# Reordering ScalarE, GpSimd and TensorE work between the two expert layers, and the last head's sum in other PSUM banks

**Profile.** How to read it: one execution, slowest core, us unless ns; L and a number is a source line. 1 busy time by engine, 2 the same in 40 slices (tenths; PEclk the granted TensorE clock), 3 DMA queues, 4 the chain that set the end, 5 groups by cost and what they waited for, 6 DMA issues and landing times.

```text
span 930.3 us, 16761 instructions
## 1 busy us (share of the span) xinstructions
PE 841.4 (90%) x4655; PEld 706.8 (76%) x4656; DVE 535.6 (58%) x978; ACT 374.3 (40%) x630; POOL 568.4 (61%) x383
## 2 busy tenths in 40 slices
PE   4899999999994599999999999999945799999994
PEld 4688888888883488888888888888733578888883
DVE  5888888888885545554454444554417344445551
ACT  2877878778783321321111201111444023443110
POOL 7576675766712788965434434445880887998474
PEclk9999999999997699999999999999967799999998
DMA  7643535344696666854434334345681766676422
GB/s 162 169 116 89 135 104 129 94 136 131 267 413 225 189 231 233 259 182 169 135 119 152 130 130 135 136 135 167 194 271 69 164 211 193 227 242 205 127 99 104
DMA packets 78354, 157.63 MB, mean 169 GB/s; under 512 B 27892, under 2 KB 28660, under 8 KB 75638
## 3 DMA queue, kind: packets, MB, share of 16 engines
q1 hardware_dynamic: 44886, 68.13, 23.9%
q10 hardware_dynamic: 26624, 67.12, 22.4%
q0 software_dynamic: 6816, 22.04, 7.3%
HBM read 107.92 MB, written 49.33 MB: 169 GB/s over the span
## 4 chain that ended last, share of the span: by engine, by line
PE 76%; POOL 9%; issue 5%; DVE 4%; ACT 2%; DMA 2%; ACTq 0%; SPq 0%; POOLq 0%; DVEq 0%
PE banks L1484 15%; PE banks L1486 15%; PE banks L1485 15%; PE banks L1316 5%; POOL arena L807 4%; PE banks L1334 4%; PE banks L1335 4%; PE banks L1499 3%; PE banks L1307 3%; PE banks L1308 3%; PE banks L1284 3%; PE banks L1346 2%; PE banks L1473 2%; POOL tokens_and_shared L332 2%; ACT arena L915 1%
## 5 line engine op out<-in xcount | busy, mean ns | idle before, releaser
L807 POOL TENSOR_TENSOR arena<-raw_ring,arena 128x1024 fp32r<-128x1024 f32 x128 | 303.1, 2399 | 184.1 <-ACT arena L1002 183.4
L1002 ACT ACTIVATE arena<-raw_ring 128x1024 fp32r<-128x1024 f32 x128 | 133.6, 1058 | 408.0 <-PE banks L1486 207.0
L1484 PE MATMUL banks<-arena,split_x 128*128 x352 | 142.8, 406 | 5.3 <-DVE split_x L516 4.4
L1484 PE MATMUL banks<-arena,split_h 128*128 x352 | 141.2, 401 | 3.6 <-DVE split_h L549 3.3
L1486 PE MATMUL banks<-arena,split_x 128*128 x352 | 139.9, 397 | 0.0
L1485 PE MATMUL banks<-arena,split_x 128*128 x352 | 139.5, 396 | 0.0
L1486 PE MATMUL banks<-arena,split_h 128*128 x352 | 137.3, 390 | 0.0
L1485 PE MATMUL banks<-arena,split_h 128*128 x352 | 136.9, 389 | 0.0
L522 DVE TENSOR_SCALAR tokens_and_shared<-banks 128x512 f32<-128x512 f32 x88 | 60.5, 689 | 106.4 <-PE banks L1486 106.4
L1156 DVE TENSOR_TENSOR arena<-banks,arena 128x384 fp32r<-128x384 f32 x192 | 99.0, 542 | 20.3 <-ACT arena L930 20.3
L1150 DVE TENSOR_REDUCE top<-banks 128x1 f32<-128x768 f32 x96 | 91.0, 948 | 20.3 <-PE banks L1308 19.5
(11 more groups left out here) (206 smaller groups left out, 1397.2 us busy)
## 6 DMA issues: line engine op xcount, KB each, us to landing
raw_ring<-in_moe_w ACTq DMA_DIRECT2D x128, 512.0 KB, 4.0
tokens_and_shared<-rows_by_slot SPq DMA_DIRECT2D x38, 256.0 KB, 3.5
rows_by_slot<-arena SPq DMA_DIRECT2D x8, 1024.0 KB
raw_ring<-in_q SPq DMA_DIRECT2D x40, 192.0 KB, 3.6
raw_ring<-in_k SPq DMA_DIRECT2D x40, 192.0 KB, 4.0
results_by_slot<-tokens_and_shared SPq DMA_DIRECT2D x29, 256.0 KB, 3.5
rows_by_slot<-arena SPq DMA_DIRECT2D x5, 1028.0 KB
results_by_slot<-arena SPq DMA_DIRECT2D x5, 1024.0 KB
```

The costliest lines, as they stand in the source:

```text
L807: gp.tensor_tensor(arena[:, lo:lo + PIECE], ring[:, slot * PIECE:(slot + 1) * PIECE], arena[:, hi:hi + PIECE].bitcast(F32), ALU.subtract). ...
L1002: act.activation(arena[:, hi:hi + PIECE], ring[:, slot * PIECE:(slot + 1) * PIECE], ACT.Copy).then_inc(w_high, 1)
L1484: pe.matmul(out_ap, left[:, 0, tile], hi, start=(b == 0), stop=False)
```

**Timings so far.**

- time, median of 3 (us): 932.22 (930.06 to 934.56)
- profiled execution: time / span (us): 932.25 / 930.3
- mean granted TensorE clock: 0.962
- TensorE busy: 841.4 us (90%)
- ScalarE busy: 374.3 us (40%)
- VectorE busy: 535.6 us (58%)
- GpSimd busy: 568.4 us (61%)
- TensorE in the chain that ended last: 76%
- GpSimd in the chain that ended last: 9%

**Computes.**

```python
# B, H, S, D = 2, 8, 768, 64; 16 clusters; N = 1536 tokens, DM = 512, E = 8, F = 1024
def _attn_ref(q, k, v, centroids):
    q_assign = argmax(q_n . c_n); k_assign = argmax(k_n . c_n)      # normalised, per head
    mask = q_assign[:, :, :, None] == k_assign[:, :, None, :]
    scores = np.where(mask, scale * np.matmul(q, k.transpose(0, 1, 3, 2)), -1000000000.0)
    return np.matmul(softmax(scores), v)

def _moe_ref(x, w_gate, w_noise, noise, w1, w2):                    # first expert layer
    noisy_logits = x @ w_gate + np.log1p(np.exp(x @ w_noise)) * noise
    top2, top2_w = two largest, softmax over the two
    out[mask] += top2_w[mask, k, None] * (np.maximum(x[mask] @ w1[e], 0.0) @ w2[e])

def _moe2_ref(x, w_gate, w1, w2, capacity):                         # second expert layer
    logits = x @ w_gate; expert_idx = argmax(logits); probs = softmax(logits)
    # the first `capacity` tokens of each expert, in order
    out[i] = gate_w[i] * (np.maximum(x[i] @ w1[e], 0.0) @ w2[e])
```

**Modification.** In the second gap ScalarE copies the row tiles right after it has scaled the gathered results; of the four weight pieces it used to split before them, the first comes after row tile 7 and the others after the last logits. GpSimd issues its last four gathers before its first four low parts instead of behind them. The logits of a tile are copied two tiles late instead of one, and turned three late instead of two. After the last head, the second part of the sum goes to bank 0 and the fold to bank 2 (score banks that are free by then) instead of bank 7, so they no longer wait for the head before to be stored, and VectorE adds the head's router share before it stores the head. The first three weight pieces are loaded from the sync queue, behind the store of the first batch, instead of from ScalarE's queue behind the last copy.

```diff
--- before.py
+++ after.py
@@ -200,6 +200,8 @@
         oh_turned = bank(6, S // 2).bitcast(BF16)
         side = bank(6, 1024)
         o_sum = bank(7, QT * FOLD).rearrange("p (t d) -> p t d", t=QT)
+        last_side = bank(0, S - 512)
+        last_sum = bank(2, QT * FOLD).rearrange("p (t d) -> p t d", t=QT)
         HALVES = ((0, 3), (3, 6))
 
         def turned_half(c):
@@ -636,6 +638,11 @@
                 sp.dma_start(rows_of[:, :, part], x_tiles[:, batch * QT:(batch + 1) * QT, part]).then_inc(st[0].x_stored, 16)
 
             store_tokens(0, (0, H))
+            sp.wait_ge(qk_split, QK_SPLITS * HEADS)
+            sp.wait_ge(cs_done, HEADS)
+            for p in range(3):
+                sp.dma_start(ring[:, p * PIECE:(p + 1) * PIECE],
+                             w1[0].rearrange("(k p) f -> p k f", p=P)[:, p, :]).then_inc(raw_landed[p], 16)
             store_tokens(1, (0, H - 1))
             store_tokens(1, (H - 1, H))
             for s in range(2):
@@ -843,11 +850,11 @@
                             gp.wait_ge(scaled_late, t + 1)
                             gp.tensor_tensor(x_tiles[:, t, :], x_first[:, t % AHEAD, :], x_tiles[:, t, :], ALU.add
                                              ).then_inc(combined, 1)
-                    low_parts(1, 1, 1, 0, PIECES // 2)
                     gp.wait_ge(st[0].all_stored, 1)
                     for t in range(EARLY, NT):
                         need(gp, combined, t - AHEAD + 1)
                         gather_results(gp, 1, t, x_first[:, t % AHEAD, :]).then_inc(gathered_late[t], 16)
+                    low_parts(1, 1, 1, 0, PIECES // 2)
 
                 gp.wait_ge(z.x_stored, 16 * (NT if s else 3))
                 gp.wait_ge(zero_stored, 16 * BLANKS)
@@ -915,13 +922,13 @@
                     act.activation(k_mask[j][D:D + C], oh_turned[GROUP:GROUP + C, :], ACT.Copy,
                                    scale=FAR, bias=-FAR).then_inc(rows_ready, 1)
 
-            def o_copy(n, part):
+            def o_copy(n, part, last=False):
 
                 act.wait_ge(values_summed, 2 * n + 1 + part)
                 if part == 0:
                     need(act, o_folded, n)
                 lo, hi = ((0, 512), (512, S))[part]
-                act.activation(o_sb[:, lo:hi], side[:, lo:hi], ACT.Copy).then_inc(o_copied, 1)
+                act.activation(o_sb[:, lo:hi], last_side if last else side[:, lo:hi], ACT.Copy).then_inc(o_copied, 1)
 
             def high(g, j, t):
 
@@ -967,7 +974,7 @@
             high(QT * HEADS - 1, 1, QT - 1)
             o_copy(HEADS - 2, 1)
             o_copy(HEADS - 1, 0)
-            o_copy(HEADS - 1, 1)
+            o_copy(HEADS - 1, 1, last=True)
 
             weights = ((w1, w2), (w1b, w2b))
 
@@ -1006,11 +1013,6 @@
                     elif ahead is not None:
                         load_piece(*ahead, p + 3 - PIECES)
 
-            act.wait_ge(qk_split, QK_SPLITS * HEADS)
-            act.wait_ge(cs_done, HEADS)
-            for p in range(3):
-                load_piece(0, 0, p)
-
             def let_go(z, tiles):
 
                 def wait(second_weight):
@@ -1047,7 +1049,6 @@
                         act.wait_ge(gathered_late[t], 16)
                         act.activation(x_first[:, t % AHEAD, :], x_first[:, t % AHEAD, :], ACT.Copy,
                                        scale=gates[:, 1, t:t + 1]).then_inc(scaled_late, 1)
-                    high_parts(1, 1, 1, (1, 2), free=let_go(st[0], whole), end=PIECES // 2)
                     def copy_logits(t):
                         act.wait_ge(tiles_summed, t + 1)
                         need(act, z.logits, t - 1)
@@ -1058,15 +1059,20 @@
                         need(act, tiles_summed, t - 1)
                         hi, lo = x_parts(t)
                         act.activation(hi, bank(3 * (t % 2), DM), ACT.Copy).then_inc(z.x_copied, 1)
-                        if t:
-                            copy_logits(t - 1)
+                        if t > 1:
+                            copy_logits(t - 2)
+                        if t == EARLY - 1:
+                            high_parts(1, 1, 1, (1, 2), free=let_go(st[0], whole), end=1)
+                    copy_logits(NT - 2)
                     copy_logits(NT - 1)
 
                     def gate_terms():
                         act.wait_ge(st[1].exp_in, 1)
                         act.activation(temp(1), temp(0), ACT.Exp).then_inc(st[1].exp_out, 1)
 
-                    high_parts(1, 1, 1, (1, 2), free=let_go(st[0], whole), middle=gate_terms, start=PIECES // 2)
+                    high_parts(1, 1, 1, (1, 2), free=let_go(st[0], whole), start=1, end=2)
+                    gate_terms()
+                    high_parts(1, 1, 1, (1, 2), free=let_go(st[0], whole), start=2)
                 act.wait_ge(z.meta_ready, 1)
                 act.wait_ge(zero_stored, 16 * BLANKS)
 
@@ -1166,7 +1172,7 @@
                     dve.wait_ge(inv_step, 2 * n + 1)
                     dve.reciprocal(inv[:, j, :], inv[:, j, :]).then_inc(inv_step, 1)
 
-            def store_head(n, j, b, h, step):
+            def store_head(n, j, b, h, step, o_sum=o_sum):
 
 
                 if step == 0:
@@ -1247,9 +1253,10 @@
             low(QT * HEADS - 1, 1, QT - 1, 0)
             invert(HEADS - 1, 1, 1)
             low(QT * HEADS - 1, 1, QT - 1, 1)
-            for j in range(2):
-                for step in range(3):
-                    store_head(HEADS - 2 + j, j, B - 1, H - 2 + j, step)
+            for step in range(3):
+                store_head(HEADS - 2, 0, B - 1, H - 2, step)
+            for step in (0, 2, 1):
+                store_head(HEADS - 1, 1, B - 1, H - 1, step, last_sum)
 
             for s in range(2):
                 z = st[s]
@@ -1317,7 +1324,7 @@
                                           probs[t % 2][:, k * P:(k + 1) * P], ident[:, :])
                     mm.then_inc(probs_turned, 1)
 
-            def sum_values(n, j, part, prepares=False):
+            def sum_values(n, j, part, prepares=False, last=False):
 
 
                 if part == 0:
@@ -1328,22 +1335,27 @@
                         pe.wait_ge(rows_ready, 2 * n + 6)
                 if part == 2:
                     pe.wait_ge(low_ready, 2 * QT * (n + 1))
-                    need(pe, head_stored, n)
+                    if last:
+                        pe.wait_ge(probs_ready, QT * HEADS)
+                    else:
+                        need(pe, head_stored, n)
                 a, b = (512, S) if part == 2 else (0, 512)
+                sums_to = last_side if last else side[:, a:b]
                 for kb in range(QT) if part == 2 else range(*HALVES[part]):
-                    pe.matmul(side[:, a:b], v_both[j][:, kb, :], p_hi[j][:, kb, a:b], start=(kb == 0), stop=False)
-                    mm = pe.matmul(side[:, a:b], v_both[j][:, kb, :], p_lo[j][:, kb, a:b], start=False,
+                    pe.matmul(sums_to, v_both[j][:, kb, :], p_hi[j][:, kb, a:b], start=(kb == 0), stop=False)
+                    mm = pe.matmul(sums_to, v_both[j][:, kb, :], p_lo[j][:, kb, a:b], start=False,
                                    stop=(kb == QT - 1))
                 if part:
                     mm.then_inc(values_summed, 1)
 
-            def fold_output(n, h):
+            def fold_output(n, h, to=7):
 
 
                 pe.wait_ge(o_copied, 2 * n + 2)
-                need(pe, head_stored, n)
+                if to == 7:
+                    need(pe, head_stored, n)
                 for t in range(QT):
-                    mm = pe.matmul(bank(7, 512)[:, t * FOLD:(t + 1) * FOLD + GROUP], o_sb[:, t * P:(t + 1) * P],
+                    mm = pe.matmul(bank(to, 512)[:, t * FOLD:(t + 1) * FOLD + GROUP], o_sb[:, t * P:(t + 1) * P],
                                    fold_all[:, bass.ds(h * FOLD, FOLD + GROUP)], start=True, stop=True)
                 mm.then_inc(o_folded, 1)
 
@@ -1387,8 +1399,8 @@
             sum_values(HEADS - 1, 1, 0)
             sum_values(HEADS - 1, 1, 1)
             fold_output(HEADS - 2, H - 2)
-            sum_values(HEADS - 1, 1, 2)
-            fold_output(HEADS - 1, H - 1)
+            sum_values(HEADS - 1, 1, 2, last=True)
+            fold_output(HEADS - 1, H - 1, to=2)
 
             for s in range(2):
                 z = st[s]
@@ -1427,11 +1439,12 @@
                     mm.then_inc(z.x_turn, 1)
                     if t > 0:
                         sum_tile(t - 1)
-                    if t > 1:
-                        turn_logits(t - 2)
+                    if t > 2:
+                        turn_logits(t - 3)
                 if s == 1:
+                    turn_logits(NT - 3)
+                    sum_tile(NT - 1)
                     turn_logits(NT - 2)
-                    sum_tile(NT - 1)
                     turn_logits(NT - 1)
                 pe.wait_ge(z.mask_ready, 1)
                 pe.wait_ge(const_ready, 32)

```

**Outcome.** The kernel now needs 0.91% less time.

The changed kernel takes 923.81 us (median of six runs, 920.46 to 925.70), the kernel before in its six runs 931.49 us; the ratio is 0.9909, with a 95% interval from 0.9893 to 0.9925. On 931.49 us that ratio is 8.5 us less (7.0 to 10.0). The ratio isn't formed from the two medians, which lie 7.7 us apart, inside that interval. The change made the kernel faster.

The account below looks back on a forecast made before the run. TensorE was taken to set the pace except in two gaps, where one chain through several engines sets the end. Gains of 8.5 (second gap), 1 (clock) and 1.4 us (first gap) sum to 10.9 us: 921.3 us, range 916.5 to 925.5.

Parts of the forecast that it names:

- ScalarE's copy comes 8.5 us earlier, and TensorE restarts as much sooner: Second gap: ScalarE copies the first row tile at about 680 instead of 688.51; TensorE restarts near 681.5 instead of 689.9.
- GpSimd's four subtractions fit into its idle 26 us and end ahead of the index: Second gap: four subtractions of 2.3 us fit GpSimd's 26.13 us idle time, ending one or two microseconds before the index.
- The clock: 1 us: Second gap, TensorE's restart: a held clock would give 4 us more; it more likely falls all the same, so 1 us counted.
- The high part after tile 7 shows little, and the later turning gives it back: Second gap: this part costs ScalarE some 1.4 us, little of it showing; turning logits later gives about as much back.
- First gap: 1.4 us: After the last head: the second sum loses its 0.96 us wait, and the logits' exponential has a shorter tail; about 1.4 us.
- the weight loads lie off this path: First gap: earlier weight loads don't count, as the index gather comes later than the four low parts; no size given.
- So the whole 8.5 us should reach routing, the scatters and the end: After the second gap: all 8.5 us of ScalarE's earlier row tile copy carry through to the kernel's end.

**Why the prediction was right, and where its sum was too large.**

The main cause of the 8.5 us is that ScalarE's four weight pieces, each of which costs GpSimd 2.3 us, no longer stand in front of the row tiles between the two expert layers (three of them come behind the last logits, one after row tile 7), and that GpSimd has its late gathers out before it needs those pieces. With only these two moves made the kernel took 0.9907 of the time before, with the whole change 0.9909. In the trace the way from the first layer's last product to the second layer's index gather fell from 45.53 us to 34.26 us with the two moves alone.

The steps of the prediction, one by one:

- *ScalarE's copy comes 8.5 us earlier, and TensorE restarts as much sooner.* Right, and a little more: from the turning of the first two tiles to the first router product it took 14.06 us before, 12.99 us in a kernel with the same order there, and 3.83 to 4.76 us in the kernels with the new order, so about 9.3 us (13.5 less 4.2). The rest is how soon the gathered results came in, which differs from run to run.
- *GpSimd's four subtractions fit into its idle 26 us and end ahead of the index.* Right. They ended at 705.73 us, and GpSimd waited another 3.15 us for the index (forecast: one or two).
- *That the two moves need each other* was not said, but the sum rests on it. ScalarE's move as made can't stand alone: GpSimd's subtractions would wait for pieces that are split behind the last logits, and the gathers behind the subtractions feed tiles 8 to 11. With the four parts put after row tile 5 and the gathers left behind the subtractions, TensorE restarted after 3.50 us as well, then stood for 13.67 us until a late gather had landed, and the kernel took 1.0081 of the time before. With only the gathers moved it took 1.0058: GpSimd's subtractions came later, and ScalarE's third part waited 6.97 us for the ring piece that the first of them frees.
- *The clock: 1 us.* The whole stretch agrees, by luck. The clock still fell, 2.4 us after TensorE had stopped, but was back 2.7 us after the restart and not 8.8 us after it. That made the way from the first to the seventh router product 2.4 us shorter (11.41 to 9.03 us), more than the 1 us counted. The way from the seventh to the twelfth grew by 1.1 us (7.13 to 8.25 us) through the next step's error, so from the first product to the index gather 31.47 us became only 30.40 us.
- *The high part after tile 7 shows little, and the later turning gives it back.* Wrong in its reason. The part on ScalarE cost little, but it lets GpSimd subtract while VectorE combines the last tiles. The last combination took 1.88 us instead of 0.74 us, and the last six router products lost 1.2 us (8.25 us against 7.06 us with that part moved behind the logits). In two other kernels with the part after tile 7, whose combination took 2.25 and 2.62 us, they took 9.03 and 9.46 us. The later turning gave nothing that shows: 30.36 us without it, 30.40 us with it. The Trainium skill, in "SBUF — State Buffer", section "Who interferes with whom", says that a VectorE instruction with two inputs from SBUF contends with a GpSimd instruction that reads SBUF, and that the order of issue decides which one blocks. The traces agree in both directions: a combination started 0.09 us ahead of a subtraction kept its 0.75 us and the subtraction took 2.88 us instead of 2.34 us; combinations started during a subtraction took 1.88, 2.25 and 2.62 us. VectorE's subtractions with one input from PSUM kept their 0.69 us beside it.
- *First gap: 1.4 us.* Right: 1.6 us in the trace, and 0.9982 of the time with this part alone. But *the weight loads lie off this path* was wrong for its start. In the kernel before, ScalarE issued the three loads from 287.92 to 290.95, and the exponential stood directly behind them at 291.00. Had they stayed there, 3.03 us of issues behind the copy at 285.73 would have let the exponential start near 288.9 and not at 288.44, so moving them is worth some 0.4 us of the 1.6 us; that is an estimate from these rows, and no run has it alone.
- *"So the whole 8.5 us should reach routing, the scatters and the end."* It did reach the last scatter (a lead of 12.48 us over the kernel before in the traces), but in the traced execution 2.06 us of it were lost up to the end. The second layer's fourth row tile can be loaded only behind the last scatter, which is GpSimd's work and no shorter than before. TensorE waited there 2.21 us instead of 0.89 us, and its clock then fell to half for 3.4 us, which it had not done before. That this follows from the change is not shown. With the two moves alone TensorE came to the place as early, found its tile sooner and waited 0.77 us, the clock stayed up, and the lead grew by 1.1 us. The stretch took 170.8 to 172.7 us in the six traced kernels whose clock didn't fall there, and 172.8 and 174.1 us in the two where it did. With 18 more transposes in that wait the clock stayed up and the stretch was 1.43 us shorter, which is no more than such differences. The first layer has the same place: TensorE waited there for its row tile and for GpSimd's parts by 0.97 us and 0.37 us, where the kernel before has no wait, and 1.05 us of lead went. There the clock stayed up. It is read from the traces alone, where all four kernels with the first gap's part take 368.5 to 369.3 us for that stretch and the others 367.8 to 368.3 us.

The forecast of 921.3 us was 10.9 us of gain; 8.5 us were measured (7.0 to 10.0). The traces hold 9.9 us of earlier restart, 1.1 us in the router's loop and 1.6 us in the first gap, 12.6 us in all, 1.7 us more than forecast; 3.1 us went in the two layers behind, and 0.9 us came from attention, which the change doesn't touch. That adds up to the 10.4 us between the two traces, so that their nearness to the 10.9 us is in part luck. The measured 8.5 us are some 2 us less than the difference of the traces. The two parts made one at a time took 0.9982 and 0.9907 of the time before, some 10 us together, but the intervals don't separate that from 8.5 us. Where the missing 2 us lie stays open: runs of the changed kernel lie between 920.46 and 925.70 us, and only one execution of each kernel was traced.

**What to carry to other kernels.**

Work that an engine does ahead of time (here the splitting of the next weights) should be put where the slowest engine of that work is idle, and taken off the whole way to the next dependency; putting it a few steps later on the same way, in front of other work that the way needs, can cost more than it gives (0.8% here). When two moves lean on each other, look at each alone: the gathers moved ahead were needed, and alone they cost 0.6%. When a sum comes out near the measurement, compare it term by term: here a clock term that was 1.4 us too small and a part on the way that was 1.1 us too cheap hid each other. And before a loss in a later stage is put down to the change, look at the same stage in other kernels with the same change: one of them lost nothing there.

**What the chip showed that was not expected.**

- A VectorE combination of two arrays in SBUF (128x512, normally 0.74 us) took 1.88, 2.25 and 2.62 us when it started during a GpSimd subtraction of 128x1024 that reads SBUF, and ended 0.55 us behind it each time. Started ahead of it, it kept its time and the subtraction took 2.88 us, not 2.34.
- A wait of TensorE of 2.21 us and another 0.36 us was enough for its granted clock to go from 1.00 to 0.50 for 3.4 us; so was one of 1.56 us and 0.37 us at the same place in another kernel. With 1.25 us and 0.37 us, and with 0.89 us and 0.37 us, it stayed at 1.00.
- After the restart in the second gap the half clock lasted 8.8 and 8.6 us when TensorE had stood for 13 and 12 us, but only 5.0 us when it had stood for 16 us (gathers alone moved) and 5.3 us in the loop after 14 us (parts after row tile 5). When it had stood for 3 to 4 us, the half clock lasted 2.7 us in one kernel, 5.8 us in another, and didn't come at all in two, though the four have the same program in this gap up to the restart. The two levels are 2.4 and 1.2 GHz. The Trainium skill, in "TensorE: Matmul & The Clock Gate", section "Part 1: The HAM clock gate", says that the point at which the clock comes back varies from run to run of the same kernel. These traces agree as far as single executions of kernels with the same program there can.
